# A second layer's down projection as two-by-two block multiplications of seven products, and bias tiles across bank pairs

### Which function is being tuned?

```python
scores = scale * q @ k.T + bias          # bias: h(log1p|i-j| / log1p(max(i,1))) @ w2, per head
x = softmax(scores) @ v                  # 4 x 576 tokens = 2304, 8 heads x 64 = 512
h = max(x @ w1, x @ w2, x @ w3)          # 512 -> 768
x = h @ w_out                            # 768 -> 512
g = sigmoid(x @ w_gate) * (x @ w_val)    # 512 -> 1536
out = g @ w2_out                         # 1536 -> 512: the product that the change rewrites
```

### What does the change do?

Two things are changed.

The plain second down projection goes. In its place, nine sets of 256 tokens are each a two-by-two block multiplication: tokens in halves of 128, inputs in halves of 768, output columns in halves of 256. Seven products a set are left, each of 6 blocks by 3 matmuls with 256 columns. The four weight sums and the four token sums of every set are made on GpSimd, high parts on ScalarE, low parts on VectorE (five of the first set's on GpSimd). The seven results are combined by VectorE and ScalarE. From the third set on, g is read into one buffer, `a_raw`, in segments of 128 tokens.

```diff
-        for t in range(TILES):
-            k, at = t // 2, P * (t % 2)
...
-            for f in range(KF2):
...
-                for s, (g, w) in enumerate(((g_h, dn2_h), (g_l, dn2_h), (g_h, dn2_l))):
-                    last = nc.tensor.matmul(bank[t % 8][:], g[k % 3][:, f, at:at + P], w[f][:],
+        for k in range(last2.SETS):
+            for n, (a, b, to) in enumerate(PRODUCTS):
+                if n < 4:
...
+                else:
+                    pe.wait_ge((last2.p1_done, last2.v_done, last2.c22_done)[n - 4], k + 1)
+                if k == 0:
+                    pe.wait_ge(last2.b_low, last2.B_LOWS.index(b) + 1)
+                last2.wait_low(pe, k, a)
+                ah, al, bh, bl = last2.a_hi[k % 2], last2.a_lo[k % 2], last2.b_hi[b], last2.b_lo[b]
+                for p in range(last2.PAIRS):
+                    for s, (x, y) in enumerate(((ah, bh), (al, bh), (ah, bl))):
+                        done = nc.tensor.matmul(bank[4 * (k % 2) + to][:, 0:N2], x[:, a, p], y[:, p],
...
 # GpSimd, after the up sums
+        pool.wait_ge(up2.prod, up2.prod_of(CH * (up2.N - 1), 6))
+        last2.b_sums(pool)
+        last2.a_set_sums(pool, 0)
+        for group in last2.POOL_LOWS:
+            last2.a_make_low(pool, op, last2.a_low_pool, 0, group)
+        for k in range(1, last2.SETS):
+            last2.a_set_sums(pool, k)
...
+    def a_set_sums(self, pool, k):
+        op = self.nc.gpsimd.tensor_tensor
...
+        self.wait_loaded(pool, k)
+        if k >= 2:
+            pool.wait_ge(self.prod, 7 * (k - 1))
+        op(s1, a21, a22, ALU.add).then_inc(self.a_sum, 1)
+        pool.wait_ge(self.a_sum, 4 * k + 1)
+        op(s2, s1, a11, ALU.subtract).then_inc(self.a_sum, 1)
+        op(s3, a11, a21, ALU.subtract).then_inc(self.a_sum, 1)
+        pool.wait_ge(self.a_sum, 4 * k + 2)
+        op(s4, a12, s2, ALU.subtract).then_inc(self.a_sum, 1)
...
+    def wait_raw_free(self, sp, k):          # SyncE, ahead of the load of set k + 1
+        sp.wait_ge(self.a_sum, 4 * k + 4)
+        sp.wait_ge(self.a_low, self.lows_to(k, (2,)))
...
 # VectorE, after the up sets
+        for k in range(1, last2.SETS):
+            a_low(k + 1, (0, 1))
+            a_low(k + 1, (2,))
+            u2_of(k)
+            a_low(k + 1, (3, 4))             # waits for all four sums of set k + 1
+            v_of(k)
+            c22_of(k)
+            a_low(k + 1, (5, 6))
+            c12_of(k)
+            c21_of(k)
```

```diff
     def pieces(self, t):
-        w = self.width(t)
-        return (w,) if w <= self.BANK else (w // 2, w // 2)
+        if t >= self.ONE:
+            return [(slice(0, self.width(t)), slice(0, self.width(t)))]
+        ahead, back = self.reach(t)
+        end = back + ahead - 1
+        cuts = sorted({0, back, end} | ({self.BANK} if end > self.BANK else set()))
...
     def flush(self, engine_op, t):
+        if t < self.ONE:
+            return engine_op(out[:, 0:back + ahead - 1], acc[:, 0:back + ahead - 1], invr, self.head_c[:, 0:1])
```

More of the change, by code:

```diff
@@ L129, in pieces, with acc @@
     def pieces(self, t):
-        w = self.width(t)
-        return (w,) if w <= self.BANK else (w // 2, w // 2)
+        if t >= self.ONE:
[3 more added lines that the diff above has]
+        cuts = sorted({0, back, end} | ({self.BANK} if end > self.BANK else set()))
+        return [(slice(c0, c1), slice(back - 1 - c0, back - 1 - c1 if c1 < back else None, -1) if c0 < back else
+                 slice(c0 - back + 1, c1 - back + 1)) for c0, c1 in zip(cuts, cuts[1:])]
     def column(self, of, t, v):
         return of[:, self.ORDER[t] * 4 + v:self.ORDER[t] * 4 + v + 1]
[L137 to L141, removed]
+    def acc(self, t):
+        if t >= self.ONE:
+            return self.one
+        return self.pairs[t % self.ACCS if t < self.PRE else 2 + t % 2].rearrange("p a c -> p (a c)")
     def on_vector(self, t):
@@ L162, in flush @@
             at = 0 if step < 0 else back - 1 + d0
[L163 to L172, removed]
+            src = acc[:, n - 1:(d0 - 1 if d0 else None):-1] if step < 0 else acc[:, d0:n]
+            last = engine_op(out[:, at:at + n - d0], src, invr, self.head_c[:, 0:1])
         return last
@@ L267, in sum @@
         pe.wait_ge(self.relu_done, (4 - self.VEC) * (t + 1))
-        for piece, n in enumerate(self.pieces(t)):
+        for to, of in self.pieces(t):
             for v in range(4):
-                last = self.nc.tensor.matmul(self.acc(t, piece)[self.BLK * v:self.BLK * v + self.BLK, 0:n], self.heads,
-                                             self.unit[t % 2][v][:, n * piece:n * piece + n], start=True, stop=True)
+                last = self.nc.tensor.matmul(self.acc(t)[self.BLK * v:self.BLK * v + self.BLK, to], self.heads,
+                                             self.unit[t % 2][v][:, of], start=True, stop=True)
         last.then_inc(self.summed, 1)
@@ L805 @@
     TMP2 = 45584
-    DN2 = (0, 1024, 26496, 27520, 50192, 51216, 48176, 29328 + 6144, 2304 + 6144, 10368 + 6144, 40976, 42128)
-    G = (29328, 2304, 10368)
-    O_SB = 37392
+    B_LO = (0, 48176, 51248, 27792, 49712, 29328, 30864)
+    B_HI = (32400, 7680, 35472, 15744, 18432, 33936, 19968)
+    A_LO = (2304, 21504)
+    A_HI = (10368, 39056)
+    A_RAW = 44432
+    O_SB = 37008
+    P1 = (9216, 9472)
+    U2 = (9728, 9984)
+    V = 17280
     def __init__(self, nc, ctx, S, rows):
@@ L1035, with __init__, groups, lows_to @@
 PRODUCTS = ((0, 0, 0), (4, 5, 1), (3, 1, 2), (5, 4, 3), (1, 2, 0), (6, 3, 2), (2, 6, 3))
+class Last:
+    PAIRS = 6
+    SET = 2 * P
+    B_HIGHS = (0, 1, 2, 5, 3, 4, 6)
+    B_LOWS = (1, 0, 5, 4, 2, 3, 6)
+    FIRST = ((0,), (4,), (3,), (5,), (1,), (6,), (2,))
+    OTHERS = ((0, 1), (2,), (3, 4), (5, 6))
+    POOL_LOWS = ((3,), (5,), (1,), (6,), (2,))
+    def __init__(self, nc, carried, weight, g_dram, out):
+        place, sem = carried.place, Space(nc, carried.space.ctx, "last_").sem
+        DM = weight.shape[1]
+        self.nc = nc
+        self.N = N = DM // 2
+        shape, operands = [P, self.PAIRS, N], [P, 7, self.PAIRS, P]
+        self.b_lo = [place(f"b_lo{x}", shape, at, F32R) for x, at in enumerate(carried.B_LO)]
+        self.b_raw = [place(f"b_raw{x}", shape, at) for x, at in enumerate(carried.B_LO)]
+        self.b_hi = [place(f"b_hi{x}", shape, at, F32R) for x, at in enumerate(carried.B_HI)]
+        self.a_lo = [place(f"a_lo{e}", operands, at, F32R) for e, at in enumerate(carried.A_LO)]
+        self.a_sums = [place(f"a_sums{e}", operands, at) for e, at in enumerate(carried.A_LO)]
+        self.a_hi = [place(f"a_hi{e}", operands, at, F32R) for e, at in enumerate(carried.A_HI)]
+        self.a_raw = place("a_raw", [P, 4, self.PAIRS, P], carried.A_RAW)
+        self.o = [place(f"o_sb{i}", [P, DM], carried.O_SB + i * DM) for i in range(4)]
+        self.p1 = [place(f"last_p1{i}", [P, N], at) for i, at in enumerate(carried.P1)]
+        self.u2 = [place(f"last_u2{i}", [P, N], at) for i, at in enumerate(carried.U2)]
+        self.v = place("last_v", [P, N], carried.V)
+        self.w_in = weight.rearrange("(h p q) (n c) -> h n q p c", h=2, q=P, n=2)
+        self.g_in = g_dram.rearrange("(f p) t -> p f t", p=P)
+        self.out = out.rearrange("(t p) d -> t p d", p=P)
+        self.SETS = g_dram.shape[1] // self.SET
+        self.b_loaded = [sem(f"b_loaded{x}") for x in range(4)]
+        self.b_sum, self.b_high, self.b_low = sem("b_sum"), sem("b_high"), sem("b_low")
+        self.a_loaded = [sem(f"a_loaded{e}") for e in range(2)]
+        self.a_sum, self.a_high = sem("a_sum"), sem("a_high")
+        self.a_low, self.a_low_pool = sem("a_low"), sem("a_low_pool")
+        self.prod = sem("prod")
+        self.p1_done, self.u2_done, self.v_done = sem("p1_done"), sem("u2_done"), sem("v_done")
+        self.c11_done, self.c12_done = sem("c11_done"), sem("c12_done")
+        self.c21_done, self.c22_done = sem("c21_done"), sem("c22_done")
+        self.o_stored = [sem(f"o_stored{i}") for i in range(4)]
+    def groups(self, k):
+        return self.FIRST if k == 0 else self.OTHERS
+    def lows_to(self, k, group):
+        own = [(n, g) for n in range(k + 1) for g in self.groups(n) if n or g not in self.POOL_LOWS]
+        return own.index((k, group)) + 1
+    def highs_to(self, k, group):
+        return [(n, g) for n in range(k + 1) for g in self.groups(n)].index((k, group)) + 1
+    def block(self, k, x):
+        if k < 2:
+            return self.a_sums[k % 2][:, 5 if x == 3 else x]
+        return self.a_raw[:, x]
+    def source(self, k, group):
+        own = slice(group[0], group[-1] + 1)
+        return (self.a_sums[k % 2] if k < 2 or group[0] > 2 else self.a_raw)[:, own]
+    def load_b(self, sp, x):
+        h, n, to = ((0, 0, 0), (0, 1, 1), (1, 0, 2), (1, 1, 3))[x]
+        sp.dma_start(self.b_raw[to][:], self.w_in[h, n]).then_inc(self.b_loaded[to], 16)
+    def load_a(self, sp, k):
+        to, t = self.a_sums[k % 2] if k < 2 else self.a_raw, self.SET * k
+        done = self.a_loaded[k % 2]
```

(231 more changed lines are left out.)

8 lines of the change are left out of this document (1 added, 7 removed).

### What did one profiled run look like?

The page is one execution under the profiler, slowest core; times in us unless marked ns, Lnnn a source line. Parts: engine busy times, 40 slices in busy tenths (PEclk is TensorE's granted clock), DMA queues, the critical chain, the costliest instruction groups (busy, mean ns, idle before and its releaser), DMA issues.

```text
span 1001.1 us, 21689 instructions
## 1 busy us (share of the span) xinstructions
PE 962.4 (96%) x8662; PEld 866.9 (87%) x8662; DVE 646.2 (65%) x1456; ACT 448.6 (45%) x1055; POOL 227.7 (23%) x349
## 2 busy tenths in 40 slices
PE   5789999999999999999999999999999999999998
PEld 2347888788779999999999999999999999788886
DVE  7997677876778875867847567576766658512110
ACT  6898888878774211112235552423233233413110
POOL 0134656556576301110010041211111110000000
PEclk9999999999999999999999999999999999999999
DMA  4875546453131031121342212231312108534320
GB/s 144 309 235 152 182 161 196 131 147 111 52 107 47 23 116 33 36 92 64 107 149 74 72 49 86 88 112 50 114 48 91 72 26 294 179 111 142 113 87 32
DMA packets 80756, 110.94 MB, mean 111 GB/s; under 512 B 7696, under 2 KB 49296, under 8 KB 80656
## 3 DMA queue, kind: packets, MB, share of 16 engines
q1 hardware_dynamic: 80656, 109.56, 34.0%
HBM read 67.97 MB, written 41.56 MB: 109 GB/s over the span
## 4 chain that ended last, share of the span: by engine, by line
PE 84%; DVE 10%; issue 2%; ACT 2%; POOL 1%; DMA 1%; DVEq 0%; SPq 0%; POOLq 0%; ACTq 0%
PE bank L1677 45%; PE bank L1714 15%; PE at_score L689 8%; PE at_out L713 6%; PE bank L1697 6%; DVE at_prob L522 4%; DVE pb_unit L220 2%; PE at_turn_lower L650 2%; PE at_score L271 1%; ACT bias_out L246 1%; PE pb_acc L271 1%; DVE t_lo L895 1%; DVE at_prob_rem L522 1%; PE at_score L682 1%; DMA h_raw<-scratch_h 1%
## 5 line engine op out<-in xcount | busy, mean ns | idle before, releaser
L1677 PE MATMUL bank<-t_hi,u_hi 128*128 128x288 f32 x1176 | 346.3, 294 | 2.6 <-DVE u_v L1329 1.7
L1677 PE MATMUL bank<-t_hi,u_lo 128*128 128x288 f32 x1176 | 346.9, 295 | 0.0
L1677 PE MATMUL bank<-t_lo,u_hi 128*128 128x288 f32 x1176 | 346.6, 295 | 0.0
L1677 PEld LDWEIGHTS bank<-t_hi,u_hi 128*128 128x128 f32 x1176 | 220.9, 188 | 4.2 <-DVE u_v L1329 2.4
L1677 PEld LDWEIGHTS bank<-t_lo,u_hi 128*128 128x128 f32 x1176 | 221.0, 188 | 0.0
L1677 PEld LDWEIGHTS bank<-t_hi,u_lo 128*128 128x128 f32 x1176 | 221.0, 188 | 0.0
L1517 ACT COPY u_p<-bank 128x288 f32<-128x288 f32 x84 | 33.2, 395 | 232.1 <-PE bank L1677 232.1
L522 DVE CUSTOM_DVE_ANT_0 at_prob<-at_score,ai_bias 128x576 f32<-128x576 f32 x128 | 91.8, 755 | 44.0 <-PE at_score L689 42.3
L492 POOL TENSOR_SCALAR at_prob<-at_prob,at_rinv 128x576 f32<-128x576 f32 x128 | 94.3, 749 | 89.4 <-DVE at_rinv L530 89.4
L577 ACT ACTIVATE at_prob<-at_prob,at_low 128x576 f32<-128x576 f32 x128 | 98.5, 774 | 0.0
L713 PE MATMUL at_out<-at_pt,ai_qkv 128*64 128x128 f32 (+1 forms) x1600 | 96.8, 267 | 0.5 <-ACT at_xo L597 0.5
(11 more groups left out here) (107 smaller groups left out, 1643.6 us busy)
## 6 DMA issues: line engine op xcount, KB each, us to landing
scratch_g<-u_r SPq DMA_DIRECT2D x24, 576.0 KB, 2.9
g_raw<-scratch_g SPq DMA_DIRECT2D x8, 1536.0 KB, 6.8
scratch_bias<-bias_out SPq DMA_DIRECT2D x36, 295.5 KB, 4.6
ai_qkv<-in_qkv SPq DMA_DIRECT2D x16, 608.0 KB, 5.5
scratch_h<-u_r SPq DMA_DIRECT2D x12, 576.0 KB, 3.1
h_raw<-scratch_h SPq DMA_DIRECT2D x8, 864.0 KB, 4.8
ai_qkv<-in_qkv SPq DMA_DIRECT2D x16, 320.0 KB, 5.1
ai_bias<-scratch_bias SPq DMA_DIRECT2D x16, 288.0 KB, 2.8
```

What stands on the lines that cost most here:

```text
L1677: last = nc.tensor.matmul(to, w[:, weight, kt], t[c][:, act, kt], start=(k < 4 and kt == 0 and s == 0), stop=(kt == 1 and s == 2), skip_gr ...
```

### What were the times without the change?

| what | value |
|---|---|
| median of 3 runs | 1002.43 us (1002.38 to 1003.34) |
| the profiled execution: its own time / its span | 1002.91 us / 1001.1 us |
| TensorE matmul busy | 962.4 us (96%) |
| VectorE busy | 646.2 us (65%) |
| ScalarE busy | 448.6 us (45%) |
| GpSimd busy | 227.7 us (23%) |
| TensorE, share of the chain that ended last | 84% |
| of that, the up products (L1677) / the second down products (L1714) | 45% / 15% |
| granted TensorE clock, mean | 1.00 |

### Did it help?

The edit cost 3.4% of the run time.

The changed kernel takes 1036.83 us, median of 5 runs (1036.4 to 1038.78), against 1002.61 us before, median of 5 (1002.38 to 1003.43). The ratio is 1.0343, 95% interval 1.0331 to 1.0354: slower by 34 us. The span of the profiled execution goes from 1001.1 to 1034.5 us.

A forecast was written before the change was run, and what follows sets the result against it. TensorE was taken to bound the stage, with the added work mostly on GpSimd; -18.6 (products) + 11 (beginning) + 7 (loop) - 2 (bias tiles) gave about -2.5 us: 1000 us, between 989 and 1012.

The forecast's parts named there:

- the beginning: First two sets of the new down products: first 5 us late, second 6 us late, behind GpSimd's sums and low parts.
- the bias tiles: Bias tiles lose their second pass, shortest 365 ns, over 18 tiles partly on the path: 2 us gained.
- The products' saving: New down products on TensorE: 1134 matmuls of 256 columns at 116 ns, 131.7 us in place of 150.26, 18.6 us removed.
- The loop of the later sets: Single raw buffer: sums 8.0 us plus next load 7.8, 15.8 us against 14.6 of products; 7 us over some six sets.
- its worst case: Later sets' loop at 17.5 us, GpSimd slowed beside VectorE, load 9 us: another 10 us, 1010 us; slower by over 0.2%: 0.35.
- VectorE's order: Later sets: VectorE holds v, and the sixth product, behind the next set's low part (953 ns); within the loop's 7 us.

### Why was the prediction wrong?

The forecast was 1000 us, between 989 and 1012; it is 1036.8. The parts were named correctly, and the two that cost were far too small: the beginning cost 32 us in place of 11, the later sets 17.6 in place of 7.

The main cause: the sums made on GpSimd. They stand on TensorE's path, ahead of the first set and in every later one, and they and VectorE's instructions with two operands in SBUF shut each other out, so that both take longer. With every sum left out, and with them only the waits for them, the kernel takes 993.6 us, 43 us less than the changed kernel and 10 less than the one before. Where the 33.4 us of span come from, by the two traces, with the 14.92 us a set that TensorE needed when no sum was in its way:

| part | us |
|---|---|
| products: 9 x 14.92 = 134.3 in place of 150.3 | -16.0 |
| the last up product: 846.8 to 862.1 | +15.3 |
| from it to the first down product: 1.0 to 0.2 | -0.8 |
| sets 0 and 1: 47.3 in place of 29.8 | +17.5 |
| sets 2 to 8: 122.0 in place of 104.4 | +17.6 |
| behind the last product: 3.1 to 2.9 | -0.2 |
| sum | 33.4 |

The gain of the bias tiles is inside these rows. In the trace with every sum left out, 15.8 us of the last up product's delay are gone (it starts at 846.3), 10.6 of sets 0 and 1 (they take 36.7 us), and all 17.6 of the later sets.

**The products' saving** was forecast at 18.6 us, by scaling with columns to 116 ns a matmul of 256. Measured: 118.4 ns (14.92 us / 126), a saving of 16.0. The mechanism was right, the size 2.6 us off.

**The beginning** was forecast at 11 us, the first set 5 us late and the second 6; it cost 32.0 (15.3, 17.5 and -0.8 in the table). This is the step that failed. It took GpSimd's work (four weight sums, four token sums, five low parts) as a queue beside the other engines and only asked when its results come: the one wait that it gave VectorE was for a finished sum. In fact, while a weight sum ran on GpSimd, each VectorE instruction with two SBUF operands stood still until it was over (3.62 us where 0.45 is usual). So VectorE fell behind in the up sets that were still running, and TensorE with it: its up matmuls stood twice, 12.1 us together, and the last up product came 15.3 us late. With the weight sums alone left out it was back at 847.0 us in place of 862.1. GpSimd was slowed in turn: its low parts of 768 elements took 2.8 us on average where 2 had been assumed, and the sums of sets 0 and 1 up to 3.3 where 1.9 had been assumed from sums without company. Of the 17.5 us of sets 0 and 1, 10.6 go when every sum is left out. Some of this is the clock: after a standstill of 6.1 us TensorE's granted clock was 0.50, and up matmuls then took 247 ns in place of 131.

**The loop of the later sets** (four sums free the only raw buffer, then the next load, then the next sums) was forecast as 15.8 us against 14.6 of products, 7 us in all. The mechanism was right: with the loads left out the round fell from 18.1 to 16.5 us, and with those sums left out to 14.92. Its terms were too small: the sums took 9.6 us in place of 8.0, because two of the four waited for VectorE's low parts, and load and issue 8.5 in place of 7.8. So it cost 17.6 us. The forecast did name GpSimd slowed beside VectorE, as its worst case and for this loop alone: 17.5 us a set, still under what happened. Its end at 1010 us left the beginning as it was.

**VectorE's order**, v (the addition that the sixth product of a set waits for) behind the low part of the next set, was named as part of the loop. Turned around, with nothing else changed, the kernel took 1027.5 us, 9 us less: 0.9 us a round, 3.4 at the end and 1.1 ahead of the rounds. Between the ends of sets 1 and 8, 7.7 of the 17.6 us went. So it is a real part of the loop, but it does not set the pace. The trace's wait table invites a stronger reading, since it puts 14.5 us of TensorE's waits on v; v was the last in a row that began with the load.

**The bias tiles** were forecast at 2 us gained; alone they give 1.3 us (ratio 0.9987, interval 0.9977 to 0.9996).

What stays open: with no sums at all, sets 0 and 1 still take about 7 us more than TensorE's own pace (36.7 us against 29.8). The trace points to the same cause: beside GpSimd's five low parts of the first set, VectorE's low parts of 1536 elements took 3.40 us in place of 1.75. No run left those five out, so that share is argued and not shown. Nor does a run part what the sums cost by their own length from what they cost by shutting VectorE out; in the later sets the rows put the second at 2.0 us a round (9.6 us in place of four times 1.9).

### What carries over to other kernels?

Before work is moved to GpSimd, look at what VectorE does in the same microseconds: where its instructions read two SBUF operands, as here, the two engines' times add, and the total has to fit into the pace of the stage. Fewer multiplications pay only when the additions they need find room: here 16 us of products were saved, and the sums cost 43. Where a single buffer is freed by late work, add up work, issue and load as one round and compare it with the pace that it feeds; and when a trace puts a wait down to the last instruction of such a round, follow the chain back before reordering it.

### What did the runs show of the hardware?

In these traces VectorE and GpSimd exclude one another by where the operands lie. Beside a running GpSimd sum, a VectorE addition of two SBUF operands took 3.62 us, until the sum was over, while additions with one operand in PSUM took 0.44 us under the same sum; and GpSimd's sums of 768 elements went from 1.83 to 3.25 us when a VectorE low part ran first. The Trainium skill, page "SBUF — State Buffer", section "Who interferes with whom", says that a VectorE instruction with two SBUF inputs contends with a GpSimd instruction that reads SBUF, and that one with at most one SBUF input does not, outside VectorE's two-port modes. This case's traces agree with both, with the 3.62 and the 0.44 us. The same page of the Trainium skill, section "SBUF: two separate sides", says that whichever of the two starts first has the shared ports for its whole instruction. The traces agree in both directions, with the 3.62 us of VectorE and the 3.25 us of GpSimd. The trace of the kernel before may have hinted at it: the same two-operand addition took 453 ns in the median and 1057 ns at most, and the GpSimd sums in its up sets were short (795 ns).

The blocked instruction is recorded as busy, not as idle: VectorE's busy time rose by 79 us in the changed kernel and by 46 us with the sums left out (691.9 us), so some 33 us of the 79 came with the sums.
